# First product of two early slots in three fp32r passes, with routing steps placed anew

## The edit

The first product of both early slots (`early_hidden`) takes nine fp32r matmuls in three passes instead of three float32 ones. For that ACT rounds both pieces of the chosen expert's first weights (`chosen_hi`), DVE takes their rests (`rest_c` into `chosen_lo`), and the early rows are split into `xnT_hi` and `xnT_lo`. The second part's place lies where expert 0's parts and `heT` will stand, so `rest_e` of expert 0 is moved: piece 0 in front of the third flags, pieces 1 and 2 behind `early_scaled(0)`, piece 3 in front of `main_parts`. On PE the routing's small matmuls stand at other places between the matmuls. The program of the sync engine's queue isn't changed; the part of it that the prediction speaks of is:

```diff
@@ -48,6 +48,7 @@
 PARTS = 4 * KD * F1 + 2 * KF1 * GT
 PARTS_J = (0, 4), (4, 5), (5, 6)
 LANE_PART = 4
+PASSES = 3 * KD
 J_EARLY = PARTS_J[1][1]
 T_EARLY = B * J_EARLY
 LO_V = 2, 3, 5
@@ -202,8 +203,8 @@
         assert used[0] == ARENA, used
 
         pf = sb("late", [P, LATE])
-        heT_hi = sb("heT_hi", [P, KF2, P], F32R)
-        heT_lo = sb("heT_lo", [P, KF2, P], F32R)
+        heT = sb("heT", [P, 2 * KF2, P], F32R)
+        heT_hi, heT_lo = heT[:, 0:KF2, :], heT[:, KF2:2 * KF2, :]
         taken = [0]
 
         def late(shape, rows=P, dt=F32):
@@ -262,7 +263,6 @@
         got_e, empty_e, take_fe, put_fe = late([2, NEARLY]), *(late([NEARLY]) for _ in range(3))
         take_e, give_e = late([NEARLY], P, U32), late([NEARLY], P, U32)
         p_got_e, p_slot_e = late([3, NEARLY]), late([NEARLY])
-        xe = [xg[i].rearrange("p (k t) -> p k t", k=KD) for i in range(NEARLY)]
         heT_e = late([KF2, P])
         wgr = [stage[:, 2 * F1 + e * DM:2 * F1 + (e + 1) * DM] for e in range(E)] + [stage[:, 0:DM]]
         spent = [stage[:, (1 + i) * DM:(2 + i) * DM] for i in range(NSPENT)]
@@ -315,6 +315,7 @@
         s_early = [sem(f"s_early{j}") for j in range(2 * EP)]
         s_xe = [sem(f"s_xe{u}") for u in range(NEARLY)]
         s_oute = [sem(f"s_oute{u}") for u in range(NEARLY)]
+        c_hi, c_lo, xeT_lo_ready = sems("c_hi c_lo xeT_lo_ready")
         xeT_mm, xeT_ready, hee_mm, hee_ready, heeT_mm, heeT_ready, yee_mm, yoe_ready = sems(
             "xeT_mm xeT_ready hee_mm hee_ready heeT_mm heeT_ready yee_mm yoe_ready")
 
@@ -360,6 +361,14 @@
 
             x = parts_e[:, bass.ds(b, 1), which, j * F1:(j + 1) * F1]
             return x.rearrange("p b c -> p (b c)")
+
+        def chosen_hi(j):
+
+            return e_at(0, 0, EP + j)
+
+        def chosen_lo(j):
+
+            return e_at(0, 1, 1) if j else heT[:].rearrange("p f t -> p (f t)")[:, 0:F1]
 
         def e_cols(b, which, at, n):
             return parts_e[:, bass.ds(b, 1), which, at:at + n].rearrange("p b c -> p (b c)")
@@ -656,8 +665,6 @@
                     pool.wait_ge(xgT_mm, s - XR + 1)
                 elif s >= XR - NEARLY:
                     pool.wait_ge(xeT_mm, XR - s)
-                elif s < NEARLY:
-                    pool.wait_ge(hee_mm, 2 * s + 2)
                 pool.indirect_dma_start(xg[s % XR], None, x2_dram,
                                         bass.IndirectOffsetOnAxis(take[:, s:s + 1], 0)).then_inc(s_xg[s % XR], 16)
 
@@ -828,12 +835,15 @@
             hidden(last, range(3, NHP))
             round_e(0, 0)
             round_e(0, 1)
+            for j in range(EP):
+                act.wait_ge(s_early[j], 16)
+                act.activation(chosen_hi(j), stage[:, j * F1:(j + 1) * F1], ACT.Copy).then_inc(c_hi, 1)
             turned_x2(last, 0)
             logits(last, 0)
 
             def early_rows(i):
                 act.wait_ge(xeT_mm, i + 1)
-                act.activation(xe[i], bk[0][:, 0:DM].rearrange("p (k t) -> p k t", k=KD),
+                act.activation(xnT_hi[:, :, i * P:(i + 1) * P], bk[0][:, 0:DM].rearrange("p (k t) -> p k t", k=KD),
                                ACT.Copy).then_inc(xeT_ready, 1)
 
             def early_hidden(i, half):
@@ -857,13 +867,13 @@
             early_hidden(0, 0)
             act.wait_ge(rt_v, RT_SHIFTED[2])
             act.activation(prob[:, T_EARLY:NT, :], shifted[:, T_EARLY:NT, :], ACT.Exp).then_inc(rt_a, 1)
+            early_hidden(0, 1)
             fresh_rows(2, bk[1])
-            early_hidden(0, 1)
             early_turned(0)
+            early_hidden(1, 0)
             round_e(0, EP)
-            early_hidden(1, 0)
+            early_hidden(1, 1)
             round_e(0, EP + 1)
-            early_hidden(1, 1)
             round_e(1, 0)
             early_turned(1)
             round_e(1, 1)
@@ -871,7 +881,7 @@
             def turned_rows(s):
                 act.wait_ge(xgT_mm, s + 1)
                 if s == 0:
-                    act.wait_ge(xeT_mm, NEARLY)
+                    act.wait_ge(hee_mm, 2 * NEARLY)
                 if s >= 2:
                     act.wait_ge(he_mm, 2 * s - 2)
                 act.activation(xnT_hi[:, :, s % 2 * P:(s % 2 + 1) * P],
@@ -1227,7 +1237,7 @@
             def early_rows(i):
                 pe.wait_ge(s_xe[i], 16)
                 if i:
-                    pe.wait_ge(xeT_ready, i)
+                    pe.wait_ge(xeT_lo_ready, i)
                 else:
                     pe.wait_ge(rt_v, RT_EARLY_CARRIED)
                 for k in range(KD):
@@ -1249,18 +1259,27 @@
             rows_out(last, 1, (lambda: turn_x2(last, 0, NT - 2), lambda: (logits(last, 0), early_rows(0)),
                                lambda: (early_rows(1), parts_early())))
 
-            def early_hidden(i, half, k):
-                if k == 0:
-                    pe.wait_ge(xeT_ready, i + 1)
-                    pe.wait_ge(s_early[half], 16)
-                    if i:
-                        pe.wait_ge(hee_ready, half + 1)
-                    else:
-                        pe.wait_ge(lg_ready, NT - 1 - GATED)
-                mm = pe.matmul(bk[2 + half][:], xe[i][:, k, :],
-                               stage[:, half * F1 + k * 512:half * F1 + (k + 1) * 512], start=k == 0, stop=k == KD - 1)
-                if k == KD - 1:
-                    mm.then_inc(hee_mm, 1)
+            def early_hidden(i, half, at):
+                u = slice(i * P, (i + 1) * P)
+                for n in at:
+                    step, k = divmod(n, KD)
+                    if n == 0:
+                        pe.wait_ge(xeT_ready, i + 1)
+                        pe.wait_ge(c_hi, half + 1)
+                        if i:
+                            pe.wait_ge(hee_ready, half + 1)
+                        else:
+                            pe.wait_ge(lg_ready, NT - 1 - GATED)
+                    elif n == KD:
+                        pe.wait_ge(xeT_lo_ready, i + 1)
+                    elif n == 2 * KD:
+                        pe.wait_ge(c_lo, half + 1)
+                    x = (xnT_hi, xnT_lo, xnT_hi)[step]
+                    w = (chosen_hi, chosen_hi, chosen_lo)[step](half)
+                    mm = pe.matmul(bk[2 + half][:], x[:, k, u], w[:, k * 512:(k + 1) * 512],
+                                   start=n == 0, stop=n == PASSES - 1)
+                    if n == PASSES - 1:
+                        mm.then_inc(hee_mm, 1)
 
             def early_turn(i, half):
                 pe.wait_ge(hee_ready, 2 * i + half + 1)
@@ -1285,22 +1304,22 @@
                 if KF2 - 1 in fs:
                     mm.then_inc(yee_mm, 1)
 
-            early_hidden(0, 0, 0)
+            early_hidden(0, 0, range(0, 4))
             turn_x2(last, 1, NT - 2, bk[7])
-            early_hidden(0, 0, 1)
+            early_hidden(0, 0, range(4, 8))
             pe.wait_ge(rt_v, RT_EARLY_P)
             logits(last, 1, bk[1])
-            early_hidden(0, 0, 2)
-            early_hidden(0, 1, 0)
-            early_hidden(0, 1, 1)
+            early_hidden(0, 0, range(8, PASSES))
+            early_hidden(0, 1, range(0, PASSES))
             turn_flags(2, (bk[1], bk[7]))
-            early_hidden(0, 1, 2)
+            early_hidden(1, 0, range(0, 2))
             early_turn(0, 0)
+            early_turn(0, 1)
+            early_hidden(1, 0, range(2, 4))
             pe.wait_ge(rt_v, RT_LEFT)
-            pe.wait_ge(xeT_ready, NEARLY)
+            pe.wait_ge(xeT_lo_ready, NEARLY)
             pe.matmul(bk[0][0:BE, 0:1], const("same", BE), n_left, start=True, stop=True).then_inc(rt_p, 1)
-            early_turn(0, 1)
-            early_hidden(1, 0, 0)
+            early_hidden(1, 0, range(4, 8))
             pe.wait_ge(rt_v, RT_SLOTS)
             pe.wait_ge(rt_a, RA_FRESH[2])
             pe.matmul(bk[1][0:BE, 0:1], const("before", BE), n_slots, start=True, stop=False)
@@ -1310,17 +1329,16 @@
             for j in range(NC):
                 mm = pe.transpose(bk[7][:, j * BE:(j + 1) * BE], hot[:, j * P:(j + 1) * P], ident[0:BE, 0:BE])
             mm.then_inc(rt_p, 1)
-            early_hidden(1, 0, 1)
-            early_hidden(1, 0, 2)
+            early_hidden(1, 0, range(8, PASSES))
+            early_hidden(1, 1, range(0, 5))
             pe.wait_ge(rt_v, RT_PLACE)
             for j in range(NC):
                 mm = pe.transpose(bk[0][:, j * BE:(j + 1) * BE], place[:, j * P:(j + 1) * P], ident[0:BE, 0:BE])
             mm.then_inc(rt_p, 1)
             pe.matmul(bk[1][0:1, 0:NSLOT], const("named", BE), ended, start=True, stop=True)
             pe.matmul(bk[1][0:1, NSLOT:2 * NSLOT], const("last", BE), ended, start=True, stop=True).then_inc(rt_p, 1)
-            for k in range(KD):
-                early_hidden(1, 1, k)
-            early_out(0, range(0, 2))
+            early_hidden(1, 1, range(5, PASSES))
+            early_out(0, range(0, 4))
             pe.wait_ge(rt_v, RT_CARRIED)
             for t in range(NT):
                 if t % LANE_PART == 0:
@@ -1328,7 +1346,7 @@
```

(30 more changed lines are left out.)

## The program it belongs to

```python
def _moe2_ref(x, w_gate, w_local, w1, w2):
    logits = np.einsum('bsd,de->bse', x, w_gate)
    local_gate = 1.0 / (1.0 + np.exp(-np.einsum('bsd,de->bse', x, w_local).squeeze(-1)))
    ...
            fresh_e = int(np.argmax(logits[b, s]))
            if s == 0 or local_gate[b, s] < 0.5:
                e = fresh_e
            else:
                e = prev_e if prev_e >= 0 else fresh_e
            ...
            p = np.exp(ls)
            p /= p.sum() + 1e-09
            h = np.maximum(x[b, s] @ w1[e], 0.0)
            out[b, s] = p[e] * (h @ w2[e])
```

## Where the time went without the edit

| | |
|---|---|
| median of 3 runs | 383.95 us (382.64 to 384.49) |
| span of the profiled execution | 382.3 us |
| PE matmul busy | 370.8 us (97%) |
| DVE busy | 283.7 us (74%) |
| ACT busy | 155.2 us (41%) |
| POOL busy | 137.6 us (36%) |
| chain that ended last: share of PE | 90% |
| weight loads `stage<-in_w`, 768 KB each, median from issue to landing | 6.7 us |
| granted TensorE clock, 200 to 260 us | 1.00 |

### Profiler output for the unedited kernel

One profiled execution on the slowest core, in us unless ns is written; L12 is line 12 of the kernel. 1 busy time (PEld: TensorE's weight loads), 2 busy tenths in 40 slices (PEclk: granted clock), 3 DMA queues, 4 the chain that ended last, 5 costly groups with the idle time before them and its releaser, 6 DMA issues.

```text
span 382.3 us, 8854 instructions
## 1 busy us (share of the span) xinstructions
PE 370.8 (97%) x3056; PEld 338.3 (88%) x3056; DVE 283.7 (74%) x630; ACT 155.2 (41%) x281; POOL 137.6 (36%) x114
## 2 busy tenths in 40 slices
PE   8899999999999999999999999999999999999992
PEld 6799999999999999999999556899999999999981
DVE  7898898888999897889878568798536853647440
ACT  6547303213311230331441353468525852555520
POOL 2999792921760560100004007213332233223231
PEclk9999999999999999999999999999999999999998
DMA  7997903301701610500047574898975197101011
GB/s 203 326 315 216 315 22 110 116 21 34 210 2 42 179 40 24 183 3 21 22 151 243 157 286 145 295 358 287 335 259 174 45 306 275 34 22 47 23 47 42
DMA packets 32925, 56.72 MB, mean 148 GB/s; under 512 B 3293, under 2 KB 20483, under 8 KB 32752
## 3 DMA queue, kind: packets, MB, share of 16 engines
q1 hardware_dynamic: 30576, 49.84, 40.2%
q0 software_dynamic: 2304, 6.30, 5.5%
HBM read 51.41 MB, written 5.51 MB: 149 GB/s over the span
## 4 chain that ended last, share of the span: by engine, by line
PE 90%; DVE 5%; issue 1%; DMA 1%; ACT 1%; POOL 0%; SPq 0%; POOLq 0%; DVEq 0%; ACTq 0%
PE bank L1050 18%; PE bank L938 7%; PE bank L940 7%; PE bank L939 7%; PE bank L1382 5%; PE bank L1354 5%; PE bank L1390 5%; PE bank L1386 5%; PE bank L1358 5%; PE bank L1361 5%; PE bank L1371 3%; PE bank L1283 3%; PE bank L955 3%; PE bank L1260 3%; PE bank L986 2%; PE bank L976 2%
## 5 line engine op out<-in xcount | busy, mean ns | idle before, releaser
L1050 PE MATMUL bank<-xnT_hi,parts 128*128 128x256 f32 x432 | 64.9, 286 | 0.6 <-issue 0.3
L1694 DVE SCALAR_TENSOR_TENSOR stage<-stage 128x384 f32<-128x384 f32 x81 | 59.2, 778 | 0.7 <-DMA stage<-in_gate_rows 0.6
L1050 PEld LDWEIGHTS bank<-xnT_hi,parts 128*128 128x128 f32 x432 | 56.8, 191 | 1.6 <-ACT xnT_hi L727 0.5
L734 ACT ACTIVATE parts<-bank 128x512 fp32r<-128x512 f32 x36 | 21.4, 595 | 88.1 <-PE bank L1050 88.0
L668 POOL DMA_INDIRECT out_y<-late x14 | 20.5, 1462 | 93.9 <-DVE late L1982 93.9
L938 PE MATMUL bank<-parts 128*128 128x384 f32 x144 | 49.3, 342 | 0.0
L940 PE MATMUL bank<-parts 128*128 128x384 f32 x144 | 48.2, 335 | 0.0
L939 PE MATMUL bank<-parts 128*128 128x384 f32 x144 | 48.2, 334 | 0.0
L816 ACT ACTIVATE parts<-stage (+1 forms) x32 | 46.1, 1485 | 0.7 <-DMA stage<-in_w 0.7
L1951 DVE TENSOR_TENSOR parts<-stage,parts x24 | 41.1, 1755 | 4.9 <-ACT parts L816 4.2
L1050 PE MATMUL bank<-xnT_lo,parts 128*128 128x256 f32 x216 | 37.4, 283 | 0.0
(11 more groups left out here) (257 smaller groups left out, 730.4 us busy)
## 6 DMA issues: line engine op xcount, KB each, us to landing
stage<-in_w SPq DMA_DIRECT2D x36, 768.0 KB, 6.7
stage<-in_w_ch SPq DMA_DIRECT2D x6, 768.0 KB, 8.2
arena<-in_k_t SPq DMA_DIRECT2D x12, 224.0 KB, 4.8
arena<-in_r_t SPq DMA_DIRECT2D x12, 224.0 KB, 4.1
arena<-in_v_rows SPq DMA_DIRECT2D x12, 192.0 KB, 4.5
arena<-in_k_rows SPq DMA_DIRECT2D x12, 192.0 KB, 3.7
x_rows<-stage SPq DMA_DIRECT2D x12, 192.0 KB, 1.9
arena<-in_r_rows SPq DMA_DIRECT2D x10, 192.0 KB, 3.9
```

The lines of the kernel that those rows point to most:

```text
L734: act.activation(hT_hi[:, 2 * q:2 * q + 2, :].rearrange("p a t -> p (a t)"), bk[6 + q % 2][:], ACT.Relu).then_inc(h_hi_ready, 1)
L1050: mm = pe.matmul(acc, w[:, k, at], x[:, k, :], start=start and k == 0, stop=stop and k == KD - 1, skip_group_check=first and q == 0)
L1694: dve.scalar_tensor_tensor(spent[n % NSPENT], x2[t % 2], 1.0, wgr[e], ALU.mult, ALU.mult, accum_out=lg[:, t, e:e + 1]).then_inc(s_spent, 1)
```

## Expected

PE was taken as the bound. Its second early output 7.3 us later (saving included), 1.3 us at the lanes and up to 1 at heT_lo were summed as +8.5 to +9.5 on 383.95: 392.5 us, between 389.5 and 396.

## On the chip

The kernel now needs 3.8% more time.

The changed kernel takes 398.15 us (median of 4 runs, 396.63 to 399.27), the kernel before beside it 383.29 us. The ratio is 1.038, with a 95% interval of 1.036 to 1.041: about 15 us slower.

A forecast was written before the change was run, and what follows sets the result against it.

The forecast's parts named there:

- Three passes save 2.1 us on PE: Early products on PE: four float32 products of 2.84 us each become nine fp32r matmuls of 2.17 us, saving about 2.1 us.
- The moved rest holds the queue, and through ACT's order PE waits: Sync queue: load (2, 1) waits for rest_e(0, 1), holding (1, 0), rounded before early_turned(1); PE begins 7.3 us later.
- The queue is released at 233.3 us, and the first piece of expert 1 lands at 239.5: Sync queue: release at 233.3, two 768 KB loads land about 239.5 by 6.7 us each; PE begins at 241.5.
- The output that follows the wait takes as long as before: PE's second early output: the prediction put its start at 241.5 and named no added time for the output itself.
- Two rests in front of DVE's last routing step cost 1.3 us at PE's next routing matmuls and up to 1 us behind: Before main_parts: two rests of 1.75 us against 2.2 us of room cost PE's lanes 1.3 us, heT_lo up to 1.
- The strongest way to the other side, 382 us if the queue isn't held: Load (1, 0) lands before ACT needs it, PE keeps 2.1 us, time 382 us; chance given for faster: 0.05.

## Review

### Why the prediction was wrong

The change is 15 us slower because it moves one subtraction on DVE, the rest of expert 0's second weight piece, behind the point where the first early slot's result is scaled (from 205 us to 232.7 us of the run). The load of the second piece of expert 2 waits for that rest, and the sync queue issues loads in order, so the loads of expert 1's first two pieces behind it wait too. ACT rounds the first of these in front of its copy of the turned rows (the turn) that PE's second early output needs, and PE stood idle for 11.66 us. With that one load moved behind the two others, the changed kernel took 384.35 us instead of 398.15; with only that one rest moved, and no three passes, the kernel before took 397.63 us. Cause and size are shown from both sides.

The forecast was 392.5 us, 389.5 to 396, slower with a chance of 0.92. The mechanism was right; two terms of the sum failed, the time until the late piece could be rounded, and the clock of PE behind the wait, which was put at nothing. Point by point:

- *Three passes save 2.1 us on PE.* They save 1.5: with the load moved as above, 25.56 us instead of 27.11 from the first early product to the first main slot. One product with nothing between its matmuls takes 2.12 us (216.35 to 218.47), as reckoned. Of the missing 0.6 us, 0.36 lies behind the products, 0.23 of it in a new wait for DVE at the routing's small matmuls; the rest lies between the pieces of the products.
- *The moved rest holds the queue, and through ACT's order PE waits.* Right, link by link: rest, issue, load, rounding, turn, PE. With ACT's turn put in front of the rounding the kernel took 395.68 us: PE's second early output ran at once, but PE then met ACT at the first main slot, after 8.8 us of waiting.
- *The queue is released at 233.3 us, and the first piece of expert 1 lands at 239.5.* This step failed. The release came at 234.5, 1.2 us later: 0.6 by the smaller saving, and 0.6 because PE reached the first early product that much later in this trace. ACT could round at 242.57, 8.1 us behind the release. I took the page's median of one load, 6.7 us from issue to landing, for the second of three loads that were issued together and beside four gathers and a store; and the sum went by 6.2 us, though 6.7 behind 233.3 is 240.0. PE began 3.1 us later than forecast, 1.2 of it by the release and 1.9 by the landing, of which 0.5 is this slip. With the third load held back until the piece was rounded it was still 8.3 us, so the third load isn't it. A load alone took 4.3 us, and a second behind it would by rate take 2.0 more; by estimate the gathers and the store make most of what is left, but no run took them away.
- *The output that follows the wait takes as long as before.* This was never written down, and it failed: after the idle time PE's clock was 0.50, the 1.2 GHz level, and eight instructions took 5.02 us instead of 2.85. This is 2.2 us. With PE kept busy through the wait by matmuls that nobody needs, the clock stayed at 1.00, the output took 2.85 us and the kernel 396.00.
- *Two rests in front of DVE's last routing step cost 1.3 us at PE's next routing matmuls and up to 1 us behind.* Measured 1.29 and 1.04 us; right. The forecast's 392.5 us is the lower end of its sum and leaves out the second of these.
- *The strongest way to the other side, 382 us if the queue isn't held.* With the one load moved, so that nothing holds the others, the kernel took 384.35 us and not 382, since PE's two waits for DVE (1.13 and 0.75 us) gave back the saving. With DVE's rests also placed so that PE waits for neither, it took 382.07 against 383.49 before, a ratio of 0.996 (0.993 to 0.998). So the idea of the passes was worth 0.4%, and where the rests were put decided the rest.

In sum: forecast +8.5 to +9.5, measured +14.9. Against the point of 392.5 us, 3.1 us are the release and the landing, 2.2 the clock and 1.0 the second wait for DVE; 0.7 goes off, since the kernel before took 383.29 us beside the changed one and not 383.95. Together that is 5.6 of the 5.7 us between forecast and result.

### What to carry to other kernels

When an instruction is moved later, look for every queue that waits for it, and then at what stands behind that wait in the queue: here one subtraction of 1.8 us put a load 14 us later (rounded at 242.57 instead of 228.74), and moving one line of the queue took 13.8 of the 14.9 us back. A wait of PE can cost more than itself, since the work behind it may start at the lower clock; here 2.2 us came on top of 11.4. A median time of a load is a price for the mean company that loads have: count what is in flight beside the one that matters, here two other loads, four gathers and a store. And what PE saves arrives only if the engine that feeds the next stage has room: the 1.5 us saved were lost to two waits for DVE until its work was placed in the gaps.

### What the runs showed of the hardware

A DVE `tensor_tensor` of 128x216 that took 0.38 us with POOL idle took 3.50 us while POOL ran a `tensor_tensor` of 128x1536 (3.51 us), though they touch different tiles: moving work to an idle POOL can stop DVE for as long as it takes, and there the kernel went from 382.94 to 386.91 us. A weight load of 768 KB that was issued second of three, beside four gathers and a store of 192 KB each, took 7.6 us from issue to landing; the median of such loads in the kernel before was 6.7, one alone took 4.3, and keeping the third load back made the second no quicker. PE's granted clock was 0.50 behind 11.66 us of idle time, and eight float32 matmul instructions took 5.02 us instead of 2.85; with matmuls in that time it was 1.00 and they took 2.85. Three passes of fp32r for a product of 128x384 by 384x512 took 2.12 to 2.17 us, the same product in float32 about 2.7.
